# Two expert tiles made of rows known before the last attention units

**Profile.** How to read it: one execution, slowest core, us unless ns; L and a number is a source line. 1 busy time by engine, 2 the same in 40 slices (tenths; PEclk the granted TensorE clock), 3 DMA queues, 4 the chain that set the end, 5 groups by cost and what they waited for, 6 DMA issues and landing times.

```text
span 1168.4 us, 19551 instructions
## 1 busy us (share of the span) xinstructions
PE 1122.6 (96%) x6050; PEld 938.1 (80%) x6051; DVE 431.9 (37%) x810; ACT 384.3 (33%) x632; POOL 135.4 (12%) x190
## 2 busy tenths in 40 slices
PE   6999959999999999996999999999999999999997
PEld 6999948888888888874788888888888888888886
DVE  4777762414234234231434323222332332233222
ACT  2454422525344444443324213121321321222112
POOL 2444423110010010011100100010010000000000
PEclk9999989999999999998899999999999999999999
DMA  9989814334353353442210200020020001000000
GB/s 200 249 235 240 211 46 145 108 126 133 101 179 108 126 179 108 127 144 90 72 37 1 73 1 1 1 72 0 0 72 0 0 9 63 0 0 36 1 1 36
DMA packets 111181, 97.22 MB, mean 83 GB/s; under 512 B 79904, under 2 KB 85280, under 8 KB 111136
## 3 DMA queue, kind: packets, MB, share of 16 engines
q1 hardware_dynamic: 98560, 67.12, 20.4%
q0 software_dynamic: 6528, 21.50, 5.7%
q10 hardware_dynamic: 6048, 8.01, 2.2%
HBM read 76.43 MB, written 20.19 MB: 83 GB/s over the span
## 4 chain that ended last, share of the span: by engine, by line
PE 51%; issue 2%; ACT 1%; DVE 0%; DMA 0%; POOL 0%; POOLq 0%; SPq 0%; ACTq 0%
PE bank L599 17%; PE bank L601 17%; PE bank L600 17%; PE bank L591 1%; DVE hl L1168 0%; ACT hh L850 0%; DMA yr<-expert_rows,cur_idx 0%; DMA out_rows<-x_out 0%; ACT x_out L857 0%; ACT junk L825 0%; POOL yr L1298 0%; DVE xl L1151 0%; ACT xh L835 0%; DVE yr L1146 0%; ACT small L828 0%
## 5 line engine op out<-in xcount | busy, mean ns | idle before, releaser
L1159 DVE TENSOR_TENSOR gated<-bank,sig 128x512 f32<-128x512 f32 x72 | 49.8, 692 | 312.5 <-ACT sig L843 312.5
L599 PE MATMUL bank<-xh,w1h 128*128 128x512 f32 x384 | 149.4, 389 | 0.0
L600 PE MATMUL bank<-xl,w1h 128*128 128x512 f32 x384 | 149.4, 389 | 0.0
L601 PE MATMUL bank<-xh,w1l 128*128 128x512 f32 x384 | 149.4, 389 | 0.0
L843 ACT ACTIVATE sig<-bank 128x512 f32<-128x512 f32 x72 | 43.1, 598 | 273.9 <-PE bank L601 273.8
L599 PE MATMUL bank<-w2h,hh 128*128 128x512 f32 x288 | 113.2, 393 | 4.4 <-DVE hl L1168 4.4
L601 PE MATMUL bank<-w2h,hl 128*128 128x512 f32 x288 | 112.2, 389 | 0.0
L600 PE MATMUL bank<-w2l,hh 128*128 128x512 f32 x288 | 112.1, 389 | 0.0
L1072 DVE TENSOR_TENSOR hidl<-bank,hidh 128x512 fp32r<-128x512 f32 x58 | 39.8, 686 | 179.0 <-ACT hidh L742 179.0
L850 ACT ACTIVATE hh<-prod 128x512 fp32r<-128x512 f32 x72 | 45.5, 632 | 153.6 <-PE bank L601 133.0
L1168 DVE TENSOR_TENSOR hl<-prod,hh 128x512 fp32r<-128x512 f32 x72 | 49.9, 693 | 95.0 <-ACT hh L850 95.0
(11 more groups left out here) (179 smaller groups left out, 1885.8 us busy)
## 6 DMA issues: line engine op xcount, KB each, us to landing
stage<-in_moe_w SPq DMA_DIRECT2D x64, 512.0 KB, 5.1
expert_rows<-tile_o ACTq DMA_DIRECT2D x29, 256.0 KB, 2.3
q_raw<-in_q SPq DMA_DIRECT2D x24, 256.0 KB, 5.5
k_raw<-in_k SPq DMA_DIRECT2D x24, 256.0 KB, 6.2
v_raw<-in_v SPq DMA_DIRECT2D x24, 256.0 KB, 3.6
out_rows<-x_out SPq DMA_DIRECT2D x24, 256.0 KB, 2.8
stage<-in_moe_w_out SPq DMA_DIRECT2D x6, 512.0 KB, 3.8
stage<-in_moe_w_gate SPq DMA_DIRECT2D x5, 512.0 KB, 5.0
```

The source lines that it names most:

```text
L599: pe.matmul(out_ap, lh, rh, start=first, stop=False)
L600: pe.matmul(out_ap, lh, rl, start=False, stop=False)
L601: return pe.matmul(out_ap, ll, rh, start=False, stop=last)
L1159: v3.tensor_tensor(gated[:], bank[GV[f % 2][0]][:, :], sig[:], ALU.mult).then_inc(s["gated_done"], 1)
```

**Old kernel.**

- median of 3 runs: 1172.1 us (1169.24 to 1172.35)
- profiled execution: 1170.24 us, span 1168.4 us, mean granted clock 0.986
- TensorE busy: 1122.6 us (96%)
- VectorE, ScalarE, GpSimd busy: 37%, 33%, 12%
- attention units: from 0 to about 161 us
- expert tiles on TensorE: from 174.9 to 541.4 us, 29 tiles
- feed-forward block: from 552.0 us

**Reference program.**

```python
for t in range(S):
    state = gamma * state + einsum('bhd,bhe->bhde', k[:, :, t], v[:, :, t])
    y[:, :, t] = scale * einsum('bhd,bhde->bhe', q[:, :, t], state)
x = y as rows (3072, 512)
logits = x @ w_gate;  e_idx = argmax(logits, axis=1)
for e in range(8):
    mask = e_idx == e
    ye = maximum(x[mask] @ w1[e], 0) @ w2[e]
    out[mask] = gate_w[mask, None] * eom[mask, e, None] * ye
xn = out / sqrt(mean(out * out) + 1e-6) * rms_g
g = xn @ w_gate2
result = (g * sigmoid(g) * (xn @ w_val)) @ w_out
```

**Change tried.** Tiles 0 and 1 ("lead" tiles) are built of rows of expert 0 that are ranked by unit 20. Their counts are taken at unit 20, their row numbers (`lead_idx`) made in `lead_rows`, and the first of them is fetched in unit 22. Their matmuls stand in the program among those of the last unit, and the routing arithmetic stands behind tile 0's work on VectorE. The general tables then cover what is left of expert 0, and experts 1 to 7. The possible tiles go from 31 to 33. The case in which the first two experts present aren't 0 and 1 is no longer a reload; expert 1 always gets a tile. PSUM banks of the tile stage are renumbered, and `xg` lies outside the buffers of the attention stage.

```diff
+LEAD = 2
+LEAD_UNITS = 20
-TILES = (TOKENS - EXPERTS) // P + EXPERTS
+TILES = (TOKENS - EXPERTS) // P + EXPERTS + LEAD
...
-        UP0, UP1, HT0, HT1, XG_T, DOWN = range(6)
+        UP0, UP1, HT0, HT1, DOWN, XG_T = range(6)
...
+            for e in range(2):
+                sp.dma_start(x_dram[ds(e * CAP, 1), :], no_row).then_inc(s["bases_set"], 16)
             for u in range(RAW):
                 load_q(u)
...
+                if u == LEAD_UNITS:
+                    pe.matmul(lead_counts, ones_b[:], seen[:, u % 2, :], start=True, stop=True, skip_group_check=True)
...
+            pe.sem_inc(s["tiles_done"], 1)
+            pe.wait_ge(s["state_ready"], with_state(last))
             turn_rows(0)
+            outputs(last)
+            ranks(last - 1)
+            pe.wait_ge(s["tileT_lo"], 1)
+            pe.wait_ge(s["lo_done"], RUN)
+            up(0, 0, 0)
+            gate_logits(last)
+            turn_x(last)
+            up(0, 0, 1)
+            ranks(last)
+            turn_hidden(0)
+            pe.wait_ge(s["xT_out"], UNITS)
+            down_tile(0, 0)
+            for a in range(1, LEAD):
+                pe.wait_ge(s["tileT_lo"], a + 1)
+                for g in range(2):
+                    up(a, 0, g)
+                turn_hidden(a)
+                down_tile(a, 0)
             pe.wait_ge(s["control_ready"], 1)
-            pe.sem_inc(s["tiles_done"], 1)
-            expert_tile(0)
-            with pe.Fori(1, SURE) as a:
+            with pe.Fori(LEAD, SURE) as a:
                 expert_tile(a)
...
+            def lead_rows():
+
+                settle(v3.tensor_scalar(lead_n[:], lead_counts[:, 0:1], float(LEAD * P), None, ALU.min))
+                settle(v3.tensor_scalar(lead_lim[:], lead_n[:], -1.0, 0.0, ALU.add, ALU.max))
+                also(v3.tensor_copy(start_e[:, 1:], con[:, C_ECAP + 1:C_ECAP + EXPERTS]))
+                also(v3.tensor_copy(start_e[:, 0:1], lead_n[:]))
+                steps[0] += 2
+                v3.tensor_scalar(lead_idx[:], con[:, C_LEAD:C_LEAD + LEAD], lead_lim[:, 0:1], None, ALU.min)\
+                  .then_inc(s["lead_ready"], 1)
...
+            choose(UNITS - 2)
+            rows_lo(0)
+            place(UNITS - 2)
+            choose(UNITS - 1)
+            place(UNITS - 1)
+            turned_lo_parts(0)
...
+            settle(v3.tensor_tensor(n_e[:], all_ends, ecap, ALU.subtract), 4)
+            settle(v3.tensor_tensor(n_e[:, 0:1], n_e[:, 0:1], lead_n[:], ALU.subtract))
...
+            for a in range(1, LEAD):
+                turned_lo_parts(a)
             gates_of_rows()
-            turned_lo_parts(0)
-            with dve.Fori(1, SURE) as a:
+            with dve.Fori(LEAD, SURE) as a:
...
+                if u == LEAD_UNITS + 2:
+                    pool.wait_ge(s["lead_ready"], 1)
+                    pool.wait_ge(x_stored[0], 8 * LEAD_UNITS)
+                    pool.wait_ge(x_stored[1], 8 * LEAD_UNITS)
+                    fetch_lead(0)
             add_seen(UNITS - 2)
+            for a in range(1, LEAD):
+                pool.wait_ge(s["tile_turned"], a)
+                fetch_lead(a)
             scatter_x(UNITS - 2)
             scatter_x(UNITS - 1)
```

More of the change, by code:

```diff
@@ L58 @@
 C_EPS = C_ROW + TILES + 1
-C_N = C_EPS + 1
+C_LEAD = C_EPS + 1
+C_N = C_LEAD + LEAD
 def constants():
@@ L79, in constants @@
     c[:, C_TILE:C_TILE + UNITS] = P * np.arange(UNITS)
-    c[:, C_NUM:C_NUM + TILES + 1] = np.arange(TILES + 1)
-    c[:, C_ROW:C_ROW + TILES + 1] = P * np.arange(TILES + 1)[None, :] + p
+    c[:, C_NUM:C_NUM + TILES + 1] = np.arange(TILES + 1) - LEAD
+    c[:, C_ROW:C_ROW + TILES + 1] = P * (np.arange(TILES + 1)[None, :] - LEAD) + p
+    c[:, C_LEAD:C_LEAD + LEAD] = P * np.arange(LEAD)[None, :] + p
     c[:, C_EPS] = EPS_RMS
@@ L128, in build @@
         slot_f = sb(ctx, "slot_f", [P, 1])
+        lead_n = sb(ctx, "lead_n", [P, 1])
+        lead_lim = sb(ctx, "lead_lim", [P, 1])
+        start_e = sb(ctx, "start_e", [P, EXPERTS])
+        lead_idx = sb(ctx, "lead_idx", [P, LEAD], U32)
         run_of = sb(ctx, "run_of", [1, TILES + 1], I32)
@@ L154, in build @@
             k_raw = sb(over, "k_raw", [P, RAW, D])
-            v_raw = sb(over, "v_raw", [P, RAW, D])
             q_s = sb(over, "q_s", [P, 2, D])
             k_s = sb(over, "k_s", [P, 2, D])
+            v_raw = sb(over, "v_raw", [P, RAW, D])
             qT = sb(over, "qT", [P, 2, PAIRS, P])
@@ L161, in build @@
             state = sb(over, "state", [P, 2, PAIRS, P])
-            block_mask = sb(over, "block_mask", [P, PAIRS, P])
+            block_mask = sb(over, "block_mask", [P, P])
             xT = sb(over, "xT", [P, KD, P])
+            xg = sb(over, "xg", [P, D])
         with ExitStack() as over:
-            xg = sb(over, "xg", [P, D])
             xgh = sb(over, "xgh", [P, KD, P], F32R)
@@ L195, in build @@
                     for n in ("run_f", "exp_f", "new_f", "last_f", "more_f", "last_new", "more_new", "mlp_f"))
-                two_f = sb(route, "two_f", [1, 2])
-                two_m = sb(route, "two_m", [1, 2])
-                wrong = sb(route, "wrong", [1, 2])
                 par_i = sb(route, "par_i", [1, 1], I32)
                 par_f = sb(route, "par_f", [1, 1])
+            over.enter_context(nc.sbuf_tensor("over_hl", [P, D], F32))
             g01h = sb(over, "g01h", [P, PIECE], F32R)
@@ L288, in ranks_at @@
         def ranks_at(u):
-            b, at = (LOG, UNITS * 2 * EXPERTS) if u < UNITS - 2 else (Q_T, 0)
-            return bank[b][:, at:at + EXPERTS]
+            at = UNITS * 2 * EXPERTS
+            return bank[LOG][:, at:at + EXPERTS]
+        lead_counts = bank[LOG][:, (UNITS * 2 + 1) * EXPERTS:(UNITS * 2 + 2) * EXPERTS]
+        all_ends = bank[LOG][:, (UNITS * 2 + 2) * EXPERTS:(UNITS * 2 + 3) * EXPERTS]
         def piece_step(i):
@@ L367, in _ @@
             sp.wait_ge(s["control_ready"], 1)
[L368 to L374, removed]
+            with sp.Fori(LEAD, TILES) as a:
                 run = sp.value_load(run_of[0:1, ds(a, 1)], min_val=0, max_val=EXPERTS - 1)
@@ L379, in _ @@
                     with sp.If(mlp_now):
-                        load_mlp(first_run + RUN * (run + 1), 0)
+                        load_mlp(RUN * (run + 1), 0)
                     with sp.Else():
[L382 to L386, removed]
+                        load_run(RUN * (run + 1), e)
+            runs = sp.value_load(flags[0:1, 0:1], min_val=0, max_val=EXPERTS - 2) + 2
+            with sp.If(sp.value_load(flags[0:1, 1:2], min_val=0, max_val=1)):
+                load_mlp(RUN * runs, 0)
+            load_mlp(RUN * (runs + 1), 1)
             def store_block(n):
@@ L509, in _ @@
             last = UNITS - 1
[L510 to L517, removed]
             def turn_rows(a):
@@ L526, in turn_rows, with up, turn_hidden @@
                 mm.then_inc(s["tile_turned"], 1)
-            def expert_tile(a):
-                first = isinstance(a, int) and a == 0
[L530 to L541, removed]
+            def up(a, at, g):
+                if not (isinstance(a, int) and a == 0):
+                    pe.wait_ge(s["relu_done"], 2 * a - 1 + g)
+                terms = [(x, wt, i) for x, wt in ((xgh, w1h), (xgh, w1l), (xgl, w1h)) for i in range(KD)]
+                for n, (x, wt, i) in enumerate(terms):
+                    mm = pe.matmul(bank[UP0 + g][:, :], x[:, i, :], wt[:, ds(at + (i * FE + g * 512), 512)],
+                                   start=(n == 0), stop=(n == len(terms) - 1))
+                mm.then_inc(s["up_done"], 1)
+            def turn_hidden(a):
+                first = isinstance(a, int) and a == 0
                 for g in range(2):
@@ L551, in expert_tile, with down_tile @@
                     mm.then_inc(s["h_turned"], 1)
-                pe.wait_ge(s["lo_done"], first_run + RUN * run + RUN)
-                if not first:
+            def down_tile(a, at):
+                if not (isinstance(a, int) and a == 0):
                     pe.wait_ge(s["tile_out"], a)
@@ L563, in expert_tile @@
                 mm.then_inc(s["tiles_done"], 1)
-            turn_rows(0)
+            def expert_tile(a):
+                at = pe.value_load(run_at[0:1, ds(a, 1)], min_val=0, max_val=HALF)
+                run = pe.value_load(run_of[0:1, ds(a, 1)], min_val=0, max_val=EXPERTS - 1)
+                pe.wait_ge(s["tileT_lo"], a + 1)
+                pe.wait_ge(s["lo_done"], RUN * run + PER)
+                for g in range(2):
+                    up(a, at, g)
+                turn_hidden(a)
+                pe.wait_ge(s["lo_done"], RUN * run + RUN)
+                down_tile(a, at)
+            pe.sem_inc(s["tiles_done"], 1)
+            pe.wait_ge(s["state_ready"], with_state(last))
+            turn_rows(0)
+            outputs(last)
[11 more added lines that the diff above has]
+            for a in range(1, LEAD):
+                pe.wait_ge(s["tileT_lo"], a + 1)
+                for g in range(2):
+                    up(a, 0, g)
+                turn_hidden(a)
```

(179 more changed lines are left out.)

78 lines of the change are left out of this document (17 added, 61 removed).

**Predicted.** TensorE sets the time where the change acts, apart from its idle gap before the expert tiles. 14.3 us gained less 2.4 added, about 12 us, gives 1160 us, 8 times in 10 between 1155.5 and 1166.

**Outcome.** New time over old: 0.9955, so close to no change.

The changed kernel takes 1165.01 us (median of 8 runs, 1163.04 to 1168.02), the kernel before 1170.99 us (median of 8): ratio 0.9955, 95% interval 0.9941 to 0.9969. It is 6.0 us faster, half of the 12 us that were forecast. The profiled execution after took 1163.04 us at a span of 1161.2 us; that is the fastest of its runs, so the two traces lie 7.2 us apart where the medians lie 6.0 apart.

What follows compares the result with a forecast made beforehand.

Steps and rivals of the forecast that it cites:

- TensorE's idle time between the last unit and tile 0: Between attention units and expert tiles: waits of 9.8 and 2.0 us plus slow-clock losses go, about 14 us in all.
- "about 1 us" for slow transposes and two short waits: After the last units: slow transposes and two short waits on their routing add about 1 us to what can go.
- the index list (which rows each tile fetches) would be ready 8 us later: Routing under tile 1: the list finishes some 8 us later than 167, behind tile 0's low parts and a few more operations.
- the rows of tile 2 would just arrive: At the end of tile 1's up products: tile 2's rows land near 180, just when TensorE has ended them.
- "I allow 0.5 us of new wait": At tile 2: 0.5 us of new TensorE wait allowed for its rows, landing near 180.
- stepping over two more absent tiles: Between the last tile's store and the next stage's first fetch, on the path: two more cost 1 to 1.5 us.
- the two small stores ahead of the first loads: At the kernel's start: two small stores before the first loads add 0.3 us.
- `lead_rows`, the arithmetic for the lead tiles' row numbers: On VectorE within unit 22: adds up to 0.5 us.
- The way to the other side: Expert 0: over 128 rows in the last four units force a 30th tile, 12.6 us, ending near 1173; slower given 0.04.

**Why the prediction was wrong.**

The main cause: the change does fill the gap behind the attention units, worth about 16 us, but it gives back some 10 us at two places: TensorE waits for the rows of the fourth expert tile, which are fetched too late (5.9 us), and two more absent tiles are stepped over on the path to the feed-forward block (4.1 us). Moving that fetch ahead of GpSimd's wait for the gates brought the changed kernel from 1165.0 to 1158.3 us; going back from 33 to 31 possible tiles brought it to 1160.5 us; both together brought it to 1154.8 us, where the kernel before takes 1171.0. The forecast was 1160 us, 12 us faster than the 1172.1 measured first; it was 6.0 us.

- That TensorE's idle time between the last unit and tile 0 would go, with the slow clock behind it: right, and sized low. Forecast about 14 us, measured 15.9 at the result of tile 1. The waits of 9.8 and 2.0 us are gone from the list. Part of the difference is the "about 1 us" for slow transposes and two short waits: in the trace before, the waits are 0.8 and 0.5 us and the slow turn of tile 0's rows costs 0.5 us (1.11 against 0.60), 1.8 in all; the rest wasn't followed up. The clock stood at 0.73 in the five microseconds from 175 us; in the changed kernel it stays at 1.00 from 151 to 196 us. The Trainium skill ("TensorE: Matmul & The Clock Gate", Part 1: The HAM clock gate) says that the idle state's clock is 1.2 GHz and the busy state's 2.4. These traces agree: 1.00 in the busy stretches, and 0.50 in the changed kernel from 198 to 200 us, after TensorE had stood for 4.3 us.
- That the index list (which rows each tile fetches) would be ready 8 us later, behind tile 0's low parts on VectorE: right (7.6 us, 167.02 to 174.59), and with it that the rows of tile 2 would just arrive: 0.3 us of wait, 0.5 allowed.
- "I allow 0.5 us of new wait": the step that failed first; the new waits and their slow clock came to some 6 us. The forecast followed the later routing only to the next fetch. It is followed by others: the gates come 7 us later too (178.4 to 185.4 us), GpSimd waits for them in program order, and its fetch for tile 3, the fourth tile, stands behind that wait. In the kernel before the same order cost nothing: the rows fetched at 183.6 us took 7.2 us to land, but weren't turned until 194.9. The changed kernel wanted its rows at 191.7 and issued the fetch at 187.9, 3.1 us behind the first of four weight pieces in SyncE's queue: 8.1 us to land, where it took 3.4 when issued at 181.5, ahead of the pieces. It cost 4.3 us of wait and 1.6 us of slow clock. With the pieces held back until the rows were in, the same late fetch landed within 3.8 us and TensorE waited for no rows (1162.8 us in all, as it then waited 3.4 us behind the late pieces); with only the early load moved behind it, the fetch still took 7.9 us and the kernel 1164.6. The Trainium skill ("DMA: Bandwidth & Descriptors", Queues, rings and completion order) says that each DMA engine goes round between the queues that have work, packet by packet. The runs fit that, since 2 MB in another queue more than doubled the time of a fetch, but none of them shows the order of the packets.
- That stepping over two more absent tiles, between the last tile's store and the first fetch of the feed-forward block, would cost 1 to 1.5 us: the right place and the right mechanism, mis-sized by a factor of three. Two more absent tiles cost 4.1 us in the traces (10.7 to 14.7 us of wait) and 4.4 us when they were added alone to the kernel before (1170.8 to 1175.2). Going back to 31 possible tiles gave 4.6 us. The forecast took only a part of the 4.2 us between store and fetch as the price of the two absent tiles already there, and gave no reason for the share. But from store to fetch it is 4.2 us with two absent tiles and 8.4 with four, so the whole stretch goes with their number, 2.1 us each; the store's landing, 2.0 us, seems to be hidden under it.
- That the two small stores ahead of the first loads cost 0.3 us: the first matmul came 1.2 us later (8.18 to 9.38), because SyncE takes 1.2 us to issue them before it issues the first load. By the turns of unit 23 the lag was 0.2 us, since TensorE's clock had risen by unit 1's first transposes, which take 0.60 us for four where they took 1.06. What it is worth at the end wasn't isolated.
- That `lead_rows`, the arithmetic for the lead tiles' row numbers, costs up to 0.5 us in unit 22: no wait shows there. The lag behind the kernel before is 0.14 us at 21.9 us and 0.19 us at 151.2 us, which leaves next to nothing for it.
- The way to the other side, a second tile for what is left of expert 0 and so a 30th in all, didn't come: 29 results are copied out in both traces.

By terms, from the traces: 15.9 gained at tile 1's result, 5.9 lost to the late rows of tile 3, 0.6 gained along the rest of the tiles, 4.1 lost at the absent tiles, 0.7 gained after; 7.2 us between the profiled executions. The two small gains weren't followed up.

**What to carry to other kernels.**

When an engine's work is moved later, follow everything that waits for it and not only the first consumer: an in-order engine that waits for a late result also holds back what stands behind that wait and doesn't need it. Put such issues ahead of the wait, and ask whether the later hour meets other transfers. A loop's absent turns have a price of their own where the end of the loop is on the path; read it from a stretch with nothing else in it, and mind that a latency beside it may be hidden under it.

**What the runs showed of the hardware.**

- An absent tile costs ScalarE 2.1 us of sequencer time (two nested branches on loaded values, waits and an increment; no instruction in the profile). The Trainium skill ("Advanced Engine Details and Errata", Control Flow Timing) gives 51 ns for a branch and 108 ns for one that compares. By these, the two nested branches would come to 0.2 us, an estimate; most of the 2.1 us must be something else, and no run here split it.
- An indirect fetch of 256 KB landed in 3.4 us with no weight piece in flight (3.8 us right behind an early load of 512 KB), and in 7.2 to 8.1 us when the first of four pieces of 512 KB had been issued 1.1 to 3.2 us ahead of it in another engine's queue.
- SyncE issued its first weight piece 6.5 us after the rows had landed that it was told to wait for (191.1 to 197.7). In its program only the loop's loaded values and branches and waits that were already met stand between the two; no run here splits that time. In the changed kernel it is 6.6 us from VectorE's last control table to the first piece (178.25 to 184.82). A wait put on an engine with such a loop acts later than it looks.
